# Attention scores by two f32r terms over 128 rows in place of three terms over two 64-row tiles, in a kernel of top-k attention and two feed-forward layers

**Trace summary.** The page is one execution under the profiler, slowest core; times in us unless marked ns, Lnnn a source line. Parts: engine busy times, 40 slices in busy tenths (PEclk is TensorE's granted clock), DMA queues, the critical chain, the costliest instruction groups (busy, mean ns, idle before and its releaser), DMA issues.

```text
span 1182.0 us, 24639 instructions
## 1 busy us (share of the span) xinstructions
PE 1134.0 (96%) x8552; PEld 995.0 (84%) x8552; DVE 807.9 (68%) x2255; ACT 727.5 (62%) x1741; POOL 596.0 (50%) x941
## 2 busy tenths in 40 slices
PE   4678999999999999999999999999999999999997
PEld 2556999999999999999999999988888888888886
DVE  7999999999999999999999992546422222223121
ACT  4888889788888888888888874444322222222221
POOL 3898668676668667677666662022222222222221
PEclk9757999999999999999999999999999999999999
DMA  5430022001121010121100102530020020010000
GB/s 154 144 121 15 11 60 68 20 15 32 26 74 43 15 33 11 34 64 50 33 15 15 32 2 90 179 125 1 1 72 1 1 72 1 1 54 1 1 37 18
DMA packets 53034, 51.39 MB, mean 43 GB/s; under 512 B 9136, under 2 KB 40368, under 8 KB 52912
## 3 DMA queue, kind: packets, MB, share of 16 engines
q1 hardware_dynamic: 52912, 49.83, 14.4%
HBM read 40.37 MB, written 9.44 MB: 42 GB/s over the span
## 4 chain that ended last, share of the span: by engine, by line
PE 92%; DVE 3%; issue 2%; POOL 2%; ACT 0%; DMA 0%; SPq 0%; POOLq 0%; DVEq 0%
PE ps L543 20%; PE ps L561 17%; PE ps L578 17%; PE ps L599 17%; PE ps L522 8%; PE ps L496 7%; PE ps L507 5%; DVE best L833 1%; PE ps L508 1%; DVE work L841 1%; POOL w_out_lo L935 1%; DVE work L813 1%; POOL scores L973 0%; POOL w_in_lo L935 0%; ACT scores L654 0%
## 5 line engine op out<-in xcount | busy, mean ns | idle before, releaser
L833 DVE MAX8 best<-work 128x8 f32<-128x288 f32 x576 | 320.1, 597 | 0.1
L1020 POOL TENSOR_TENSOR elu_lo<-elu_h,elu_hi 128x512 fp32r<-128x512 f32 x72 | 92.8, 1289 | 357.9 <-ACT elu_hi L633 357.9
L841 DVE MATCH_REPLACE8 work<-best,work 128x288 f32<-128x288 f32 (+1 forms) x432 | 232.1, 542 | 0.0
L915 DVE TENSOR_SCALAR exp_h<-exp_h 128x512 f32<-128x512 f32 x72 | 30.8, 428 | 239.9 <-ACT exp_h L774 239.9
L543 PE MATMUL ps<-xT_hi,w_in_hi 128*128 128x256 f32 x576 | 177.0, 307 | 0.0
L561 PE MATMUL ps<-gT_hi,w_out_hi 128*128 128x256 f32 x576 | 173.0, 300 | 0.4 <-DVE gT_lo L864 0.4
L774 ACT ACTIVATE exp_h<-ps 128x512 f32<-128x512 f32 x72 | 43.0, 597 | 199.0 <-PE ps L578 199.0
L543 PE MATMUL ps<-xT_lo,w_in_hi 128*128 128x256 f32 x576 | 163.5, 284 | 0.0
L543 PE MATMUL ps<-xT_hi,w_in_lo 128*128 128x256 f32 x576 | 163.2, 283 | 0.0
L561 PE MATMUL ps<-gT_hi,w_out_lo 128*128 128x256 f32 x576 | 162.3, 282 | 0.0
L561 PE MATMUL ps<-gT_lo,w_out_hi 128*128 128x256 f32 x576 | 161.9, 281 | 0.0
(11 more groups left out here) (74 smaller groups left out, 2804.6 us busy)
## 6 DMA issues: line engine op xcount, KB each, us to landing
qT_twice_raw<-qT SPq DMA_DIRECT2D x128, 64.0 KB, 2.3
w_in_raw<-w_in SPq DMA_DIRECT2D x8, 1024.0 KB, 5.2
w_out_raw<-w_out SPq DMA_DIRECT2D x8, 1024.0 KB, 5.5
kT_halves_raw<-kT SPq DMA_DIRECT2D x64, 72.0 KB, 2.4
ffn_yT<-yT_of_tiles SPq DMA_DIRECT2D x18, 256.0 KB, 2.7
v_rows<-v SPq DMA_DIRECT2D x16, 256.0 KB, 2.9
yT_raw<-ffn_yT SPq DMA_DIRECT2D x4, 1024.0 KB, 6.1
out<-out_rows SPq DMA_DIRECT2D x16, 256.0 KB, 2.5
```

The source lines that it names most:

```text
L833: nc.vector.max(best[:, u.t % 3, 1 + n * EIGHT:1 + (n + 1) * EIGHT], row(u, n)).then_inc(done, 1)
L841: nc.vector.match_replace(row(u, n), best[:, u.t % 3, 1 + n * EIGHT:1 + (n + 1) * EIGHT], row(u, n), LOWEST).then_inc(chain if n < 2 else ...
```

**Timings so far.**

| what | us |
|---|---|
| median of 3 runs | 1182.12 (1182.08 to 1182.56) |
| the profiled execution: own time | 1183.97 |
| the profiled execution: span | 1182.0 |
| PE busy | 1134.0 (96%) |
| PEld (weight loads) busy | 995.0 (84%) |
| DVE busy | 807.9 (68%) |
| ACT busy | 727.5 (62%) |
| POOL busy | 596.0 (50%) |

**Reference program.**

```python
batch, n_heads, seq, head_dim = (4, 8, 576, 64)   # q, k, v: 0.1 * randn
...
def _attn_ref(q, k, v):
    top_k = 32
    scores = 1.0 / np.sqrt(D) * np.matmul(q, k.transpose(0, 1, 3, 2))
    kth = np.partition(scores, -top_k, axis=-1)[..., -top_k:-top_k + 1]
    scores = np.where(scores >= kth, scores, -1000000000.0)
    scores = scores - np.max(scores, axis=-1, keepdims=True)
    attn = np.exp(scores)
    attn = attn / (np.sum(attn, axis=-1, keepdims=True) + 1e-09)
    return np.matmul(attn, v)
...
# x: the heads of attn_out side by side, 2304 x 512; w_in 512 x 2048, w_out 2048 x 512
h = x @ moe_w_in;  x = (h - np.tanh(h)) @ moe_w_out
h = x @ moe2_w_in; x = np.where(h > 0, h, np.exp(np.minimum(h, 0)) - 1) @ moe2_w_out
```

**Change tried.** The keys of a head are loaded twice, all 576 columns into partitions 0 to 63 and again into 64 to 127. ScalarE makes the high part of the lower copy only (`under`), with zeros above it; GpSimd subtracts that in f32r, so that `keys` holds the high part in partitions 0 to 63 and the low part in 64 to 127. A contraction over 128 rows of q_hi (which stands twice) with it gives high by high and high by low at once, and one of q_lo gives the other two terms, so a unit has four matmuls of 288 columns over 128 rows in place of six over 64. Each key split is now two pieces on ScalarE and two on GpSimd. The splits of keys are spread, at most one head in a slot where that is possible. In ScalarE's slot the splits of q and of keys come after the tanh and the copy of the turned weights. The attention output goes to the space of xT_lo in the ring, not to two buffers of its own.

```diff
     RAW = 4
     SCORES = 5
+    KEPT = 3
     qgroups = []
...
     k_order = sorted(first_use, key=lambda bh: (first_use[bh], bh))
     k_split_slot = {}
-    for n, bh in enumerate(k_order):
-        k_split_slot.setdefault(first_use[bh] - 3, []).append(n)
+    slot = T
+    for n, (b, h) in reversed(list(enumerate(k_order))):
+        freed = last_use[b - 1, h] + 1 if b > 0 else -1
+        slot = max(min(first_use[b, h] - 3, slot - 1), freed)
+        k_split_slot.setdefault(slot, []).insert(0, n)
     q_blanks = [n for n, group in enumerate(qgroups) if group[0].tail]
...
         xt_at = at[0]
         xt_hi = place("xT_hi", [P, KC, RING * P], F32R)
+        xt_raw = place("xT_raw", [P, KC, RING * P], offset=at[0])
         xt_lo = place("xT_lo", [P, KC, RING * P], F32R)
...
         attention_at = at[0]
-        keys_hi, keys_lo, keys_raw = place_split("kT_halves", [P, H, HALF])
+        keys_raw = place("kT_raw", [P, H, S], offset=at[0])
+        keys = place("kT_high_low", [P, H, S], F32R)
+        under = place("zeros_over_kT_high", [P, KEPT, HALF], F32R)
         vals = place("v_rows", [P, FULL + 1, PAIRS, 2 * D])
...
         wk = place("work", [P, 2, S])
         pt = place("weights_T", [P, 2, FULL + 1, P])
-        tail_raw = place("tail_xT", [P, KC, P])
-        tile_raw = place("tile_xT", [P, KC, P])
         attention_end = at[0]
...
         blank_set, ident_set, floor_set, zeros_set, power_set = (
             sem("blank_set"), sem("ident_set"), sem("floor_set"), sem("zeros_set"), sem("power_set"))
+        under_set = sem("under_set")
         w_high, w_split = sem("w_high"), sem("w_split")
...
                     sp.wait_ge(scored, last_use[b - 1, h] + 1)
                 for half in (0, 1):
-                    sp.dma_start(keys_raw[half * D:half * D + D, h, :], kT[b][:, h, half * HALF:(half + 1) * HALF]
-                                 ).then_inc(k_in[h], DMA)
+                    sp.dma_start(keys_raw[half * D:half * D + D, h, :], kT[b][:, h, :]).then_inc(k_in[h], DMA)
...
                     pe.wait_ge(q_in[n % QRING], 2 * DMA)
                     pe.wait_ge(k_in[u.head], 2 * DMA)
-                    products = ((q_raw, keys_raw),)
-                else:
-                    pe.wait_ge(q_split, n - Q_RAW + 1)
-                    pe.wait_ge(k_split, k_split_of[u.batch, 2 * u.pair + 1 if u.tail else u.head] + 1)
-                    products = ((q_hi, keys_hi), (q_hi, keys_lo), (q_lo, keys_hi))
-                after(pe, copied, u.t)
-                after(pe, folded, 2 * u.t)
-                parts = ((0, 2 * u.pair), (1, 2 * u.pair + 1)) if u.tail else ((place_, u.head),)
-                terms = [(e, h, l, r) for e, h in parts for l, r in products]
-                for i, (e, h, l, r) in enumerate(terms):
+                    after(pe, copied, u.t)
+                    after(pe, folded, 2 * u.t)
                     for half in (0, 1):
                         rows = slice(half * D, half * D + D)
-                        mm = pe.matmul(ps[:, half, 0:HALF], l[rows, n % QRING, e * P:(e + 1) * P], r[rows, h, :],
+                        mm = pe.matmul(ps[:, half, 0:HALF], q_raw[rows, n % QRING, place_ * P:(place_ + 1) * P],
+                                       keys_raw[rows, u.head, half * HALF:(half + 1) * HALF], start=True, stop=True)
+                    mm.then_inc(scored, 1)
+                    return
+                last = k_split_of[u.batch, 2 * u.pair + 1 if u.tail else u.head]
+                pe.wait_ge(q_split, n - Q_RAW + 1)
+                pe.wait_ge(k_split, 2 * last + 2)
+                pe.wait_ge(copied, u.t)
+                pe.wait_ge(folded, 2 * u.t)
+                parts = ((0, 2 * u.pair), (1, 2 * u.pair + 1)) if u.tail else ((place_, u.head),)
+                terms = [(e, h, q) for e, h in parts for q in (q_hi, q_lo)]
+                for half in (0, 1):
+                    for i, (e, h, q) in enumerate(terms):
+                        mm = pe.matmul(ps[:, half, 0:HALF], q[:, n % QRING, e * P:(e + 1) * P],
+                                       keys[:, h, half * HALF:(half + 1) * HALF],
                                        start=(i == 0), stop=(i == len(terms) - 1))
...
                 b, h = k_order[n]
                 sc_e.wait_ge(k_in[h], (b + 1) * 2 * DMA)
-                high(keys_hi[:, h, :], keys_raw[:, h, :]).then_inc(k_high, 1)
+                for half in (0, 1):
+                    i = 2 * n + half
+                    after(sc_e, k_split, i - KEPT + 1)
+                    high(under[D:P, i % KEPT, :], keys_raw[D:P, h, half * HALF:(half + 1) * HALF]).then_inc(k_high, 1)
...
                 e = event_of[u.t]
                 sc_e.wait_ge(attended, e + 1)
+                tile = R + u.batch // 2 if u.tail else u.tile
+                cols = x_columns(tile)
+                if u.pair == 0 and seq_of[tile] >= RING:
+                    sc_e.wait_ge(h_done, (seq_of[tile] - RING) // GN * FC + FC)
                 if u.tail:
-                    half = u.batch % 2
-                    if u.pair == 0 and half == 0 and u.batch > 0:
-                        sc_e.wait_ge(x_split, seq_of[R + u.batch // 2 - 1] + 1)
-                    to = tail_raw[:, u.pair, half * D:(half + 1) * D]
-                    high(to, ps[:, B_OUT, 0:D]).then_inc(x_out, 1)
+                    at_col = cols.start + u.batch % 2 * D
+                    high(xt_raw[:, u.pair, at_col:at_col + D], ps[:, B_OUT, 0:D]).then_inc(x_out, 1)
                 else:
-                    if u.pair == 0 and u.tile > 0:
-                        sc_e.wait_ge(x_split, seq_of[u.tile - 1] + 1)
-                    high(tile_raw[:, u.pair, :], ps[:, B_OUT, 0:P]).then_inc(x_out, 1)
+                    high(xt_raw[:, u.pair, cols], ps[:, B_OUT, 0:P]).then_inc(x_out, 1)
...
                 sc_e.wait_ge(x_out, event_of[last_unit_of[tile]] + 1)
                 after(sc_e, y_saved[seq_of[tile] % RING], seq_of[tile] // RING * DMA)
-                raw = tail_raw if tile >= R else tile_raw
-                high(xt_hi[:, :, x_columns(tile)], raw[:, :, :]).then_inc(x_high, 1)
+                high(xt_hi[:, :, x_columns(tile)], xt_raw[:, :, x_columns(tile)]).then_inc(x_high, 1)
...
                     for j in range(GN):
                         copy_y(y_in[s - 1] // FC, j)
+                if s in h_in:
+                    tanh_step(h_in[s])
+                if exped_u:
+                    copy_turned(exped_u)
                 if s in q_split_slot:
...
                 for n in k_split_slot.get(s, ()):
                     k_high_part(n)
-                if s in h_in:
-                    tanh_step(h_in[s])
-                if exped_u:
-                    copy_turned(exped_u)
                 for n in w_slot.get(s, ()):
...
             nc.vector.memset(best[:, :, 0:1], 0.0).then_inc(floor_set, 1)
             nc.vector.memset(vals[0:P - REST, FULL, :, :], 0.0).then_inc(zeros_set, 1)
+            nc.vector.memset(under[0:D, :, :].bitcast(F32), 0.0).then_inc(under_set, 1)
             for s in range(-1, LAST + 1):
...
                 po.wait_ge(x_high, seq_of[tile] + 1)
                 cols = x_columns(tile)
-                raw = tail_raw if tile >= R else tile_raw
-                nc.gpsimd.tensor_tensor(xt_lo[:, :, cols], raw[:, :, :], xt_hi[:, :, cols], ALU.subtract).then_inc(x_split, 1)
+                nc.gpsimd.tensor_tensor(xt_lo[:, :, cols], xt_raw[:, :, cols], xt_hi[:, :, cols], ALU.subtract
+                                        ).then_inc(x_split, 1)
...
             def k_low_part(n):
                 b, h = k_order[n]
-                po.wait_ge(k_high, n + 1)
                 if b == 0 and h < RAW:
                     po.wait_ge(scored, RAW)
-                nc.gpsimd.tensor_tensor(keys_lo[:, h, :], keys_raw[:, h, :], keys_hi[:, h, :], ALU.subtract
-                                        ).then_inc(k_split, 1)
+                for half in (0, 1):
+                    i = 2 * n + half
+                    cols = slice(half * HALF, (half + 1) * HALF)
+                    po.wait_ge(k_high, i + 1)
+                    nc.gpsimd.tensor_tensor(keys[:, h, cols], keys_raw[:, h, cols], under[:, i % KEPT, :], ALU.subtract
+                                            ).then_inc(k_split, 1)
...
                                     base=0, pattern=[[-1, P]], channel_multiplier=1).then_inc(ident_set, 1)
             po.wait_ge(floor_set, 1)
+            po.wait_ge(under_set, 1)
             for s in range(-1, LAST + 1):
```

**Effect.** The kernel needs nearly the same time, 0.3% less.

| | us | ratio to before |
|---|---|---|
| before, 7 runs | 1182.08 (1181.02 to 1184.1) | 1 |
| after, 7 runs | 1178.44 (1176.55 to 1179.4) | 0.997, 95% interval 0.9959 to 0.9981 |

What follows compares the result with a forecast made beforehand. The prediction took TensorE to bound the middle of the kernel: 1182 less 18 us for ordinary units, plus 1 for tails, plus 2 for early key splits, gives 1167 us, range 1159 to 1178 us.

Steps and rivals of the forecast that it cites:

- what bounds the middle: 200 to 400 us: TensorE sets the time, busy for the whole stretch at full clock; VectorE busy 188.2 of 200 us.
- what TensorE wins: Slot without attend: tile-change gaps go, last y to second h matmul falls from 1.03 to 0.76 us, 0.27 us less.
- the first gap stayed: Slots with an attend before: the gap into the scores stays, only those behind go, about 0.07 us less.
- The forecast term: TensorE's scores: 107 ordinary units at 0.17 us win 18 us; 16 tail units at 0.06 us lose 1 us.
- half of the ordinary units have no attend ahead of their scores: The 107 ordinary units: half of each kind, with and without attend before, so 0.17 us less for each.
- VectorE, 94% busy, would not take over: Middle: VectorE has 6% left and slots get 4% shorter, so it just doesn't become the limit.
- the doubled splits were charged only from 50 to 100 us: Doubled key splits, 0.81 us more on GpSimd for a head, charged for some four heads from 50 to 100 us.
- move nothing where TensorE is full: Where TensorE is full: the larger key loads and the new order on ScalarE cost or win nothing.
- the start: 50 to 100 us: some four heads' doubled key splits among the weight splits add 2 us.
- strongest way to the other side: Gaps stay, each unit pays a fourth step, 16 us, plus 3 us early: 1201 us; chance of slower 0.08.

**Why the prediction had TensorE's gain nearly right and missed what the splits cost.**

**The main cause.** The change has two parts that work against each other, and both were timed by themselves. TensorE's four matmuls over 128 rows, put alone into the kernel before, took it from 1182 to 1168.4 us. The rest of the change (the double key loads, the double splits, their spread over slots, the new order on ScalarE and the new place of the attention output), with the old row-tiled matmuls put back, made 1190.7 us. Together they are 1178.4 us: of 13.6 us won, 10.0 are given back. 8.2 of these 10 come from the second piece of every key split: with only one piece for a head on ScalarE and GpSimd, and the double loads kept, the kernel took 1170.3 us. The remaining 1.8 us were not split further; 0.7 us of lateness is already there at the first unit, whose key load is twice as large and takes 3.0 us in place of 2.3 us in the chain of waits.

**Right: what bounds the middle, and what TensorE wins.** The work is cut into 144 units of 128 query rows, and in the middle TensorE spends a slot of some 4.7 us on each. The prediction read from the timeline that going from the full array to 64-row tiles and back costs gaps, and that they go with the change: 1.03 us from the last y matmul to the second h matmul became 0.77 us, forecast 0.76 us. Behind an attend, which works in column tiles, the first gap stayed, as forecast; in the trace of after the second matmul there still comes 0.24 us behind the first, and not 0.13 us:

```profile
307.50 0.40 PE L506 MATMUL ps<-kT_high_low,qT_twice_hi 128*128 128x288 f32 x1
307.74 0.29 PE L506 MATMUL ps<-kT_high_low,qT_twice_lo 128*128 128x288 f32 x1
```

The Trainium skill, page "TensorEngine Tiling (Array Packing)", section "Key Properties", says that changing the tiling mode drains TensorE. The trace agrees: at each change the first matmul behind it, and the one that follows, each start about 0.1 us later than the pace has it, and the full-array matmuls of different lines follow each other at the pace. The forecast term was 17 us (18 for ordinary units, less 1 for tails); TensorE's part alone measured 13.6 us. So the mechanism was right and its size 3.4 us too large. About 1.5 us of that is the step that half of the ordinary units have no attend ahead of their scores: around the tail units attend runs in every slot, and 43 units there won 2.1 us, not 3.6 us. That VectorE, 94% busy, would not take over was right: in the kernel with TensorE's part alone TensorE is busy for all of 200 to 400 us and VectorE for 192 of it, and from 120 to 690 us TensorE has 0.4 us of idle time.

```profile
200.00:400.00 200.00, 200.00 (x1873) 192.97 (x1873) 192.04 (x592) 172.44 (x446) 143.67 (x255) 1.00 0.12 33
```

**Wrong: the doubled splits were charged only from 50 to 100 us and put at nothing in the middle.** The prediction gave no reason for this term; it said only that the larger key loads and the new order on ScalarE "move nothing where TensorE is full". This is the step that cost most: some 5 of the 11 us by which the result missed the forecast. GpSimd was 70% busy from 200 to 400 us before the change (140.65 us), which looks like room. But the keys of a batch are split in eight slots in a row. In such a slot of the kernel after, one in which a pair of q is split too, GpSimd's timeline is:

```profile
350.81 0.73 POOL L998 TENSOR_TENSOR gT_lo<-gT_raw,gT_hi 128x256 fp32r<-128x256 f32 x1 [1.29 <-ACT gT_hi L644]
351.50 0.74 POOL L962 TENSOR_TENSOR qT_twice_lo<-qT_twice_raw,qT_twice_hi 128x256 fp32r<-128x256 f32 x1
352.20 1.56 POOL L973 TENSOR_TENSOR kT_high_low<-kT_raw,zeros_over_kT_high 128x288 fp32r<-128x288 f32 x2
353.86 0.26 POOL L979 TENSOR_SCALAR best<-best 128x1 f32<-128x1 f32 x1
354.20 0.20 POOL L983 TENSOR_TENSOR bias_and_sums<-best 128x2 f32<-128x2 f32 x1
354.35 0.73 POOL L993 TENSOR_TENSOR gT_raw<-gT_raw,tanh_h 128x256 f32<-128x256 f32 x1
355.18 0.75 POOL L989 TENSOR_SCALAR scores<-scores,bias_and_sums 128x576 f32<-128x576 f32 x1
355.89 0.74 POOL L998 TENSOR_TENSOR gT_lo<-gT_raw,gT_hi 128x256 fp32r<-128x256 f32 x1
```

From one gT_lo to the next it is 5.08 us, in which GpSimd waits for no other engine, where TensorE wants a slot each 4.66 us (units 120 to 140, without key splits: 93.2 us for 20). The next slot, without a split of q, takes 4.61 us. All eight slots take 39.6 us in place of 8 x 4.66 = 37.3 us, and GpSimd waits for others for 0.33 us of it. With one piece for a head the same eight slots take 36.6 us, and TensorE (the first busy time; the fifth is GpSimd's) has no idle time. First after, then with one piece:

```profile
350.81:390.43 39.62, 38.55 (x346) 36.15 (x345) 36.40 (x112) 37.04 (x96) 37.10 (x62) 1.00 0.17 47
345.55:382.15 36.60, 36.60 (x341) 35.38 (x341) 35.29 (x110) 34.46 (x89) 31.27 (x53) 1.00 0.19 53
```

GpSimd's work decides when ScalarE gets the biases of its cut (1.3 us of waits from 338 to 376 us) and when TensorE gets the low parts for y (0.7 us of waits of its weight loads), so both are late. Leaving out GpSimd's second piece alone gave back 4.4 us, ScalarE's alone 2.3 us, both 8.2 us. Followed unit by unit through the two traces, 5.3 us of the 8.2 arise behind the twentieth of the 144 units, where the prediction had put nothing.

**Wrong: that the new order on ScalarE moves nothing.** With the splits put back ahead of the tanh and the copy of the turned weights, and all else as after, the kernel took 1189.3 us, 10.9 us more. So the net gain hangs on the new order: without it the change would have been 7 us slower than before. This step did not make the forecast too low, since the kernel after has the new order; it hid what doubled splits do when they stand ahead. Between ScalarE and GpSimd the pieces go through a ring of three buffers. Two pieces and the wait for a free buffer between them, ahead of the copy of the turned weights, left TensorE idle for 1.52 us at an attend; in that whole trace ScalarE waits for a free buffer for 7.6 us, in the kernel after for 1.6 us. What the order is worth without the doubled splits was not tried.

**Mis-sized: the start.** Forecast were 2 us, although four heads at 0.81 us are 3.2 us, and for the stretch from 50 to 100 us; in the trace of after GpSimd's key pieces of the first batch run from 16.3 to 56.7 us. By the copies of the scores on ScalarE the kernel after is 7.6 us late at unit 20 and 4.7 us at unit 24 of 144, against one execution of before. Comparing new kernels with each other, single executions that compare to about 2 us, tells parts of it. The second pieces of the splits make 2.9 us there (the kernel with one piece for a head is that much ahead of the kernel after at unit 20). TensorE waits for GpSimd's pieces twice, 4.9 us in all, and 1.7 us with one piece for a head. One of these waits:

```profile
46.03 0.58 PE L506 MATMUL ps<-kT_high_low,qT_twice_hi 128*128 128x288 f32 x1 [2.24 <-POOL kT_high_low L973]
```

With the row-tiled matmuls back in the kernel after, unit 20 is 2.3 us earlier, so the four full matmuls, for which the prediction had no term there, may cost something in this stretch; it is hardly more than the noise. From 50 to 100 us TensorE's mean granted clock was 0.64 before and 0.76 after, between the levels of 1.2 and 2.4 GHz. From 90 to 100 us in the kernel after it was 0.50, the lower level, and there the steps follow each other in 0.24 us, not in 0.13 us:

```profile
93.39 0.44 PE L506 MATMUL ps<-kT_high_low,qT_twice_lo 128*128 128x288 f32 x1
93.63 0.44 PE L506 MATMUL ps<-kT_high_low,qT_twice_hi 128*128 128x288 f32 x1
93.87 0.44 PE L506 MATMUL ps<-kT_high_low,qT_twice_lo 128*128 128x288 f32 x1
```

A fourth step costs more there than at full clock. The first, larger load of keys makes 0.7 us. The rest of the 7.6 us, and how much of the 2.3 us is the clock of one execution, stays open.

The prediction's strongest way to the other side, that the gaps would stay and each unit would pay for a fourth step (1201 us), did not occur.

**What to carry to other kernels.**

Price an added instruction in the slot that has most of its engine's other work, and over the slots in a row that have it, not by the engine's mean busy share: GpSimd was 70% busy on average, but needed 5.08 us for a slot of 4.66 us and 39.3 us for eight of them, which should take 37.3 us. When a bound engine is made faster, list the engines that come next for the shorter slot. The same added work cost 10.0 us behind the shorter slot and 8.6 us behind the long one; that this difference is more than noise is not shown. Where engines run in order, put preparatory work behind what the bound engine waits for; here that placement alone was worth 10.9 us, three times the net gain.

**What was not expected of the hardware.**

Four full-array matmuls of 288 columns beat three concurrent pairs of 64-row tiles, although a pair costs no more time than one full matmul (0.13 us): the gaps that go with a change of tile mode are about 0.1 us at each of four matmuls, 0.4 us for a slot without attend, against 0.13 us for the fourth step. Between attends that run in every slot only the gap behind the scores goes, and the exchange won about 0.05 us for a unit in place of 0.16 us. In the early stretch, where TensorE is in part at the low clock and waits for others, the same exchange may lose (2.3 us by the twentieth unit in one pair of executions, hardly more than their noise).
